# Attention scores computed on quarters of the TensorE array, from a compact Q

### Which function is being tuned?

```python
k_sum = k.reshape(B, H, nb, 32, D).max(axis=3)      # 24 block keys
v_sum = v.reshape(B, H, nb, 32, D).mean(axis=3)
local = where(|i - j| < 16, scale * q @ k.T, -1e9)  # a band
short = scale * q @ k_sum.T + log(32)
a = softmax(concat([local, short]))                  # a / (sum + 1e-9)
x = a @ concat([v, v_sum])
h = relu(x @ w_in); gate = sigmoid(conv3(h)); x = (h * gate) @ w_out
out = x + relu(layernorm(x) * g_ln @ w_ch1) @ w_ch2
```

### Which lines change?

The queries stay compact: `qT` holds both heads of a pair in 64 rows each, without zeros, and ScalarE fills it in one copy of 128 rows where there were two of 64. For each block the scores are two matmuls, one per head, each with 64 rows and 64 columns of the array. Odd blocks swap the column halves of the heads. Even blocks write to one PSUM bank and odd ones to the other, so each step uses both banks, and a step's scores wait for all score maxima of the step before. The high part of the first output of each pair is moved from ScalarE to VectorE. The means of V go to another place in PSUM and at another point of the order, and the order of the splits changes.

```diff
-        qBD = [at("qBD0", [P, NQ, P], F32, Y_AT), at("qBD1", [P, NQ, P], F32)]
+        qT = [at("qT0", [P, S], F32, Y_AT), at("qT1", [P, S], F32)]
...
+        def scores_at(n, j):
+            c = KW * (2 * (n % 2) + j // 2)
+            return ps_s[j % 2][:, c:c + KW]
+        def half_of(j, h):
+            u = (h + j) % 2
+            return slice(D * u, D * (u + 1))
...
-            if p < 2:
-                return ps_o[p][:, GT:GT + P]
-            return ps_kq[:, 0:P] if p < NPAIR - 1 else ps_kq[:, TOK0:TOK0 + P]
+            return ps_o[1 if p == 1 else 0][:, GT:GT + P]
...
             def x_low(n):
-                dve.wait_ge(xh_done, n + 1)
                 hi, lo, src = x_parts(n)
+                if n % GPP == 0:
+                    dve.wait_ge(o_ready, n + 1)
+                    nc.vector.tensor_copy(hi, src).then_inc(xd_done, 1)
+                    dve.wait_ge(xd_done, n // GPP + 1)
+                else:
+                    dve.wait_ge(xh_done, n - n // GPP)
                 nc.vector.tensor_tensor(lo, src, hi.bitcast(F32), ALU.subtract).then_inc(x_done, 1)
...
-            for n in range(4, NG):
+            for n in range(6, NG):
                 p, t = n // GPP, n % GPP
                 if n + 1 < NG:
                     score_max(n + 1)
-                if t == 2 and p + 2 < NPAIR:
+                if t == 0:
                     row_sums(n)
-                    key_max(p + 2)
+                    x_low(n - 4)
+                    x_low(n - 3)
+                elif t == 1:
+                    x_low(n - 3)
+                    row_sums(n)
+                elif p + 1 < NPAIR:
                     means_out(p + 1)
...
+                    row_sums(n)
+                    if p + 2 < NPAIR:
+                        key_max(p + 2)
+                        window_keys(p + 2)
...
             def queries(p, parts=(slice(0, NQ),)):
...
-                    for h in range(2):
-                        r = slice(D * h, D * (h + 1))
-                        ins = nc.scalar.copy(qBD[p % 2][r, n, r], src[r, TOK0 + QB * n.start:TOK0 + QB * n.stop].rearrange("p (n c) -> p n c", c=QB))
+                    ins = nc.scalar.copy(qT[p % 2][:, QB * n.start:QB * n.stop], src[:, TOK0 + QB * n.start:TOK0 + QB * n.stop])
...
             def scores(n):
...
-                if n >= 2:
-                    pe.wait_ge(mx_done, GB * (n - 1))
+                if n >= 1:
+                    pe.wait_ge(mx_done, GB * n)
                 for j in range(GB):
                     b = block_of(n, j)
-                    ins = nc.tensor.matmul(ps_s[n % 2][:, KW * j:KW * (j + 1)], qBD[p % 2][:, b], kW[p % 2][:, b],
-                                           start=True, stop=True)
+                    for h in range(2):
+                        r = slice(D * h, D * (h + 1))
+                        ins = nc.tensor.matmul(scores_at(n, j)[half_of(j, h)], qT[p % 2][r, QB * b:QB * (b + 1)],
+                                               kW[p % 2][r, b], start=True, stop=True, skip_group_check=True)
...
-                if p >= 3:
-                    block_means(p - 1)
                 transposes(kn[:, p % 2], ps_kq, ktr_ready)
...
             for n in range(3, NG):
                 p, t = n // GPP, n % GPP
                 probs_t(n - 1)
-                if n == 3:
-                    scores(5)
                 if t == 0 and p < NPAIR - 1:
                     queries_t(p + 1)
-                if n > 3 and n + 2 < NG:
+                if n + 2 < NG:
                     scores(n + 2)
+                if t == 1 and p + 1 < NPAIR:
+                    block_means(p + 1)
```

More of the change, by code:

```diff
@@ L201, in conv_gated_attention_kernel @@
         pt_ready, pts_done, o_ready = sem("pt_ready"), sem("pts_done"), sem("o_ready")
-        xh_done, x_done = sem("xh_done"), sem("x_done")
+        xh_done, xd_done, x_done = sem("xh_done"), sem("xd_done"), sem("x_done")
         h_ready, h_done, t0_done = sem("h_ready"), sem("h_done"), sem("t0_done")
@@ L586, in _ @@
             for c in range(2):
-                nc.vector.memset(qBD[c][:], 0.0).then_inc(zero_done, 1)
-            for c in range(2):
                 nc.vector.memset(kW[c][:, 0, 0:WIN], 0.0).then_inc(zero_done, 1)
@@ L613, in means_out @@
                 if p >= 2:
+                    dve.wait_ge(o_ready, GPP * (p - 1) + 1)
                     dve.wait_ge(v_in[(p - 2) % 3], v_loads(p - 2))
@@ L625, in score_max @@
                     m = 0 if b == 0 else (2 if b == NQ - 1 else 1)
-                    nc.vector.tensor_tensor_reduce(out=sm[:, n % 2, j], in0=ps_s[n % 2][:, KW * j:KW * (j + 1)],
+                    nc.vector.tensor_tensor_reduce(out=sm[:, n % 2, j], in0=scores_at(n, j),
                                                    in1=mask[:, m], scale=-SCALE, scalar=3.0e38,
@@ L668, in gate @@
                                         ALU.subtract).then_inc(hg_done, 1)
-            dve.wait_ge(zero_done, 7)
+            dve.wait_ge(zero_done, 5)
             dve.wait_ge(pool_link, POOL_LINKS)
@@ L698, in _ @@
             row_sums(3)
-            for n in range(4, NG):
+            x_low(0)
+            row_sums(4)
+            score_max(5)
+            score_max(6)
+            row_sums(5)
+            x_low(1)
+            means_out(2)
+            key_max(3)
+            window_keys(3)
+            for n in range(6, NG):
                 p, t = n // GPP, n % GPP
@@ L702, in _ @@
                     score_max(n + 1)
-                if t == 2 and p + 2 < NPAIR:
+                if t == 0:
                     row_sums(n)
-                    key_max(p + 2)
-                    means_out(p + 1)
[L707 to L718, removed]
+                    x_low(n - 4)
[4 more added lines that the diff above has]
+                elif p + 1 < NPAIR:
+                    means_out(p + 1)
+                    row_sums(n)
+                    if p + 2 < NPAIR:
+                        key_max(p + 2)
+                        window_keys(p + 2)
                 if n == COLS_STEP + 1:
                     dve.wait_ge(cols_ready, 1)
-                    means_out(NPAIR - 1)
                     nc.vector.tensor_copy(cols[:], ps_kq[:, 0:KD + 3 * KF]).then_inc(cols_done, 1)
@@ L728, in _ @@
                         nc.vector.memset(hb[:, c, S + 1:S + 2], 0.0).then_inc(pad_done, 1)
+            row_sums(NG - 1)
+            x_low(NG - 4)
             x_low(NG - 3)
@@ L882, in queries @@
                 act.wait_ge(qtr_ready, p + 1)
-                if p < 2:
-                    act.wait_ge(zero_done, p + 1)
                 if p >= 2:
@@ L949, in _ @@
             exps(4)
-            x_high(0)
             probs_out(2)
             queries(2)
+            exps(5)
+            probs_out(3)
             x_high(1)
-            probs_out(3)
-            for n in range(5, NG):
+            x_high(2)
+            probs_out(4)
+            for n in range(6, NG):
                 p, t = n // GPP, n % GPP
                 exps(n)
-                if n == 5:
-                    x_high(2)
+                if t == 0 and n > 6:
+                    x_high(n - 2)
+                if t == 2:
+                    x_high(n - 3)
                 probs_out(n - 1)
-                x_high(n - 2)
+                if n == 7:
+                    x_high(4)
                 if t == 0 and p < NPAIR - 1:
@@ L1147, in block_means @@
                     pe.wait_ge(q_done, p + 1)
+                else:
+                    pe.wait_ge(x_done, GPP * (p - 2) + 1)
                 for a in range(3):
@@ L1188, in scores @@
                     if p < 2:
-                        pe.wait_ge(zero_done, 7)
+                        pe.wait_ge(zero_done, 5)
                 if n == 1:
                     pe.wait_ge(q_done, 1)
-                if n >= 2:
-                    pe.wait_ge(mx_done, GB * (n - 1))
+                if n >= 1:
+                    pe.wait_ge(mx_done, GB * n)
                 for j in range(GB):
                     b = block_of(n, j)
-                    ins = nc.tensor.matmul(ps_s[n % 2][:, KW * j:KW * (j + 1)], qBD[p % 2][:, b], kW[p % 2][:, b],
-                                           start=True, stop=True)
+                    for h in range(2):
+                        r = slice(D * h, D * (h + 1))
+                        ins = nc.tensor.matmul(scores_at(n, j)[half_of(j, h)], qT[p % 2][r, QB * b:QB * (b + 1)],
+                                               kW[p % 2][r, b], start=True, stop=True, skip_group_check=True)
                 ins.then_inc(s_ready, 1)
@@ L1227, in outputs @@
                         ins = nc.tensor.matmul(ps_o[n % 3][r, QB * j:QB * (j + 1)], vW[p % 3][0:KW, b, r],
-                                               pts[0:KW, n % 2, P * j + QB * h:P * j + QB * (h + 1)],
+                                               pts[0:KW, n % 2, P * j:P * (j + 1)][:, half_of(j, h)],
                                                start=True, stop=True, skip_group_check=True)
@@ L1262, in _ @@
```

(3 more changed lines are left out.)

### What did one profiled run look like?

One profiled execution on the slowest core, in us unless ns is written; L12 is line 12 of the kernel. 1 busy time (PEld: TensorE's weight loads), 2 busy tenths in 40 slices (PEclk: granted clock), 3 DMA queues, 4 the chain that ended last, 5 costly groups with the idle time before them and its releaser, 6 DMA issues.

```text
span 478.7 us, 8262 instructions
## 1 busy us (share of the span) xinstructions
PE 464.8 (97%) x2951; PEld 416.1 (87%) x2951; DVE 278.8 (58%) x619; ACT 210.6 (44%) x516; POOL 264.6 (55%) x409
## 2 busy tenths in 40 slices
PE   7888989999999999999999999999999999999997
PEld 7777778898989988988898889899988999899985
DVE  6867677488756795985673454267563343233333
ACT  3988788834334666524533423333401331233110
POOL 3557777899801400037888777891006388878100
PEclk9999999999999999999999999999999999999999
DMA  9898952221100200000122022202020112211003
GB/s 220 176 214 211 215 136 71 60 75 47 42 0 1 88 1 0 1 0 25 65 89 88 13 77 89 66 23 89 1 110 23 43 46 88 89 48 42 0 1 131
DMA packets 60677, 33.58 MB, mean 70 GB/s; under 512 B 44609, under 2 KB 53853, under 8 KB 60637
## 3 DMA queue, kind: packets, MB, share of 16 engines
q1 hardware_dynamic: 59068, 32.66, 24.4%
q10 hardware_dynamic: 1568, 0.39, 0.4%
HBM read 28.72 MB, written 3.15 MB: 67 GB/s over the span
## 4 chain that ended last, share of the span: by engine, by line
PE 89%; SPq 6%; issue 2%; DVE 1%; POOL 1%; DMA 1%; ACT 0%; DVEq 0%; POOLq 0%
PE two L1406 9%; PE two L1407 9%; PE two L1405 9%; PE two L1382 8%; PE two L1385 8%; PE two L1384 8%; PE two L1242 5%; PE two L1244 5%; PE two L1243 5%; PE two L1312 5%; PE two L1313 5%; PE two L1311 5%; PE two L1197 2%; PE two L1227 2%; PE two L1208 2%
## 5 line engine op out<-in xcount | busy, mean ns | idle before, releaser
L1382 PE MATMUL two<-combo,wa 128*128 128x384 f32 x224 | 75.8, 338 | 0.1
L1407 PE MATMUL two<-wv,h 128*128 128x512 f32 x192 | 75.4, 393 | 0.0
L1385 PE MATMUL two<-combo,wa 128*128 128x384 f32 x224 | 75.3, 336 | 0.0
L1406 PE MATMUL two<-wv,h 128*128 128x512 f32 x192 | 75.3, 392 | 0.0
L1384 PE MATMUL two<-combo,wa 128*128 128x384 f32 x224 | 75.2, 336 | 0.0
L1405 PE MATMUL two<-wv,h 128*128 128x512 f32 x192 | 75.0, 391 | 0.0
L548 POOL TENSOR_TENSOR asum<-wst 128x256 f32<-128x256 f32 x26 | 22.8, 875 | 94.6 <-PE two L1244 50.2
L577 POOL TENSOR_TENSOR wa<-wst,wa 128x256 fp32r<-128x256 f32 x39 | 29.6, 788 | 40.8 <-ACT wa L1025 40.8
L511 POOL TENSOR_SCALAR pn<-ex,rinv 128x120 f32<-128x120 f32 x96 | 33.5, 368 | 24.3 <-DVE rinv L639 24.3
L542 POOL TENSOR_TENSOR wa<-asum,wa 128x256 fp32r<-128x256 f32 x52 | 44.2, 850 | 4.3
L1053 ACT ACTIVATE h<-u 128x384 fp32r<-128x384 f32 x32 | 16.9, 527 | 61.4 <-DVE u L851 53.7
(11 more groups left out here) (114 smaller groups left out, 1014.6 us busy)
## 6 DMA issues: line engine op xcount, KB each, us to landing
wst<-in_moe_w_ch SPq DMA_DIRECT2D x26, 512.0 KB, 3.4
vW<-in_v SPq DMA_DIRECT2D x16, 240.0 KB
kn<-in_k SPq DMA_DIRECT2D x15, 192.0 KB, 3.6
qn<-in_q SPq DMA_DIRECT2D x15, 192.0 KB, 3.7
out<-y SPq DMA_DIRECT2D x11, 256.0 KB, 2.0
wst<-in_moe_w_in SPq DMA_DIRECT2D x8, 256.0 KB, 3.1
wst<-in_moe_w_out SPq DMA_DIRECT2D x8, 256.0 KB, 2.9
vW<-vs SPq DMA_DIRECT2D x16, 72.0 KB
```

Of the source, the lines that this page charges most:

```text
L1382: nc.tensor.matmul(o, wk[:, 0, kk], ck[:, 0, kk], start=(first and kk == 0), stop=False, skip_group_check=True)
L1385: ins = nc.tensor.matmul(o, wk[:, 1, kk], ck[:, 0, kk], start=False, stop=(kk == 1), skip_group_check=True)
L1406: nc.tensor.matmul(o, hi, vl, start=False, stop=False, skip_group_check=True)
L1407: ins = nc.tensor.matmul(o, lo, vh, start=False, stop=(f == NFP - 1 and c == 1), skip_group_check=True)
```

### How fast was the old version?

| | |
|---|---|
| median time | 480.55 us |
| the profiled execution's own time / its span | 480.42 us / 478.7 us |
| TensorE busy (span) | 464.8 us, 97% |
| VectorE, ScalarE, GpSimd busy | 278.8, 210.6, 264.6 us |
| granted TensorE clock | 1.00 throughout |

### What was predicted before the run?

Loads were taken to bound the kernel up to about 46.6 us, TensorE behind that. Gains of 3.2 us (about nine steps) and 1.5 us (last three or four) sum to 4.7 us, giving 475.9 us, range 472.5 to 479.8.

### Faster or slower?

Faster: a run takes 1.0% less time than it did.

The changed kernel takes 475.97 us (median of four runs, 475.21 to 476.92) where the kernel before takes 480.6; the ratio is 0.9895 with a 95% interval of 0.9867 to 0.9923. In a second set on another chip it took 475.56 us beside 480.48, a ratio of 0.9891 (0.9872 to 0.9909). The profiled execution took 475.21 us, the lowest of the four, with a span of 473.4 us; the span before was 478.7.

The account below looks back on a forecast made before the run.

Parts of the forecast that it names:

- Four quarters overlap: Scores on TensorE: if quarters overlap like V's means, sixteen passes take about 0.6 us, so 0.45 us a step leaves TensorE.
- ScalarE's relief: Query copies of 1.60 us a pair become about 0.8, one 0.38 us split goes to VectorE: 0.4 us a step less.
- The step that failed: Steps behind the loads: 2.6 to 2.7 us of work per engine, idle time kept by maxima wait and later splits; 3.05 us expected.
- nine steps at 0.35: About nine attention steps behind the loads gain 0.35 us each, 3.2 us in sum.
- the last steps with the next layer's matmuls: Last three or four steps, TensorE full with the next layer: 0.45 us gained each, 1.5 us in sum.
- The first nine steps: Up to about 46.6 us the chain runs through loads, DMA engines 98% busy; these steps gain next to nothing.
- The other side: Row halves do not overlap, sixteen passes take 1.05 us or more, step grows 0.1 us: about 482 us; chance of slower 0.11.

### Why was the prediction right, and where its reasons were not?

The forecast was 475.9 us, and 475.97 were measured. The main cause of the gain: behind the point where the loads hold the kernel up, a step of attention takes 2.96 us in place of 3.44 (outputs of step 9 to those of step 18: 46.7 to 77.7 us before, 46.4 to 73.0 after). That is 4.4 of the 5.3 us by which the profiled span is shorter. Either half of the change shortens that step by itself: less work on TensorE and ScalarE alone takes it to 3.11 us, the new order alone to 3.03. TensorE is full behind attention, and the 5.3 us gained by step 23 are still there at the end of the span.

Point by point:

**Four quarters overlap, as forecast.** The scores were put at 0.6 us a step, from the means of V, which use four column groups; they take 0.64. With two quarters at a time they take 1.04 us and the kernel 478.3 us. The Trainium skill, in the overview of "TensorEngine Tiling (Array Packing)", gives four independent tiles of 64 by 64; the trace agrees: four quarter passes start within 20 ns, and the next four 103 ns later, where two full-array passes take 223 ns from start to start. With the start and the end of a group, which hardly shrink, the gain a step is 1.05 / 0.64 = 1.6. The Trainium skill says in the first gotcha of the same page that different row tiles cannot access one PSUM bank at the same time. With two quarters at a time each couple of passes takes the two row halves of the array and writes to the two partition halves of one bank, and its two passes start 6 or 7 ns apart while couples are 102 ns apart, so for different partitions of a bank the measurement differs from that sentence.

**ScalarE's relief, as forecast in size.** The copies fell from 1.60 to 0.80 us a pair. With them in two pieces again the kernel takes 476.9 us, 1.3 more, so about a fifth of the 6.4 us of ScalarE's time that this is over eight pairs reaches the end.

**The step that failed: the new order was put at nothing but kept idle time.** The prediction took the shorter step from less work on TensorE and ScalarE (0.45 and 0.4 us a step), and named of the new order only the wait and the later splits that keep some idle time. The first part holds: with the new form of the scores alone (compact queries, quarters, two banks), in the old order, a step takes 3.11 us from step 9 to step 18 and the kernel 477.7 us. The second does not. In the changed kernel with the scores over the full array and the old copies, TensorE's work is the old one (24.2 us in eight steps), and yet a step takes 3.03 us and the kernel 476.6 and 477.8 us on two chips, where the kernel before takes 480.3 and 480.5. The order had TensorE idle for 0.4 us in eight steps, where it had been idle for 3.3. So the halves do not add up in this stretch: they save 3.0 and 3.7 us of nine steps each alone, and 4.4 together. How much the second half adds to the first is known only roughly, since two executions of the changed kernel differ by 1.5 us in these nine steps, and by the medians on one chip the order alone stands 2.2 us behind both together. What the new order's own parts are worth stays open. With the first split of each pair back on ScalarE, and a wait that this needs, the kernel takes 478.5 us, but in its profiled execution 2.2 us of the loss came ahead of step 9, with a longer wait for V and a lower clock behind it.

**Terms of the sum.** Forecast were 3.2 us for nine steps at 0.35; its own steps, 3.44 before and 3.05 after, give 0.39, or 3.5 us. Measured are 4.4, or 0.49 a step. The work that it gave to a step, 2.6 to 2.7 us on each engine, is near what is measured (2.6 to 2.8 us a step); the idle time on top was put too high. Forecast were 1.5 us for the last steps with the next layer's matmuls; measured are 0.6 (step 18 to step 23 in 14.2 us in place of 14.8). One was too small and one too large by about as much, which is luck in part.

**The first nine steps: right in size, wrong in cause.** The prediction had the loads bound the kernel before up to 46.6 us, since the chain ran through them and the DMA engines were 98% busy. But steps 2 to 9 ran at (46.7 - 22.9) / 7 = 3.40 us there, the pace of those behind; and with the loads reordered so that TensorE's matmuls never waited for one in that stretch, step 9 still came at 46.8 us. The engines and the loads were equally slow: at step 6 the outputs started 0.2 us after the copied probabilities that they also need. The changed kernel gained 2.3 us by step 5, then waited for loads at step 6 and lost all of it. Behind that the clock falls to half; with transposes of a constant that kept it up, steps 7 and 8 came 1.2 us earlier and the kernel took 476.2 us, the same. With the means spread ahead of the next V, the wait moved from one load to the other, step 9 came at 46.5 us and the kernel took 476.6 us. So in the changed kernel the loads do bound this stretch, and the lead of 2.3 us went there. A kernel that moves fewer bytes there, without making GpSimd wait, was not measured.

**The other side.** The feared 482 us would have needed row halves that do not overlap; they do. The wait for all maxima costs TensorE 0.5 us in eight steps of the changed kernel, less than the 0.1 us a step of that case.

### What carries over to other kernels?

A chain that runs through transfers, with the DMA engines full, does not show that the transfers are the bound: compare the pace of the steps there with the pace elsewhere, look when the other operand was ready, and reorder the transfers to see whether anything moves. Where four engines hand a step round and none is over 90% busy, the order of the work inside each can be worth as much as the work taken away: here the order alone gained 2.7 and 3.7 us on two chips and the shorter work alone 2.6. Test each part alone and both together, since their gains overlap (4.9 us here): in the stretch of nine steps, one comparison would have given 3.0 or 3.7 of the 4.4 us to whichever part was tested. When one engine is relieved, look for the next wait ahead of time; here it was for the loads in the first half.

### What did the runs show of the hardware?

The granted clock fell to 0.50 in some places where TensorE had waited for loads: from 36 to 40 us in the changed kernel, behind waits of 1.57 and 0.57 us, and from 48 to 52 us where transposes had filled the first wait, behind waits of 1.44 and 1.09 us. It did not fall behind each such wait. In the changed kernel's execution of 477.12 us TensorE waited 2.59 us in one piece at step 15, and the clock stayed at 1.00 from 60 to 76 us:

```profile
66.35 0.69 PE L1251 MATMUL two<-pts,vW 120*64 120x64 f32 x16 [2.59 <-DMA vW<-vs]
```

The Trainium skill, "TensorE: Matmul & The Clock Gate", Part 1, has 1.2 GHz as the state of an idle engine; the trace agrees where the clock fell, and there the waiting is paid a second time (V's means 1.43 us for 0.86), but keeping the clock up with transposes gave no time: 476.2 us.

The spread of the runs grew as well. The kernel before mostly stays between 480.1 and 481.2 us; the changed one went from 475.1 to 477.1. The wait at step 15 is the difference that shows: 2.59 us in the execution of 477.12 us, 0.3 in that of 475.21.

What stays open: with two quarters at a time the kernel took 478.3 us, more than with the full array in the same order (476.6 on that chip, 477.8 on another), although the scores take as long (1.04 and 1.1 us a step) and ScalarE has less to copy. In their profiled executions, which are 0.8 us apart, the distance is there by step 9 (47.5 against 46.6 us): the clock shows 0.76 and 0.82 from 36 to 44 us with two quarters, and 1.00 with the full array. No run separates the clock from the rest.
